# Agent attention and two routed expert layers: the identity matrix is made by another engine

**Profiler page.** How to read it: one execution, slowest core, us unless ns; L and a number is a source line. 1 busy time by engine, 2 the same in 40 slices (tenths; PEclk the granted TensorE clock), 3 DMA queues, 4 the chain that set the end, 5 groups by cost and what they waited for, 6 DMA issues and landing times.

```text
span 1497.1 us, 46659 instructions
## 1 busy us (share of the span) xinstructions
PE 1377.2 (92%) x14154; PEld 1070.5 (72%) x14155; DVE 1072.5 (72%) x4254; ACT 879.4 (59%) x2431; POOL 564.9 (38%) x611
## 2 busy tenths in 40 slices
PE   7889798887699999999999999889999999999995
PEld 5888687776467676767767677667777777677764
DVE  2349999888788888888888887665555555555553
ACT  3456555554467777767777676545555555555553
POOL 1004567656533333333333333233343333333333
PEclk8999898887799999999999999999999999999997
DMA  4765474332232222221212111121111111111110
GB/s 124 207 209 175 127 221 130 105 105 84 65 120 58 58 71 64 63 71 52 71 57 58 43 55 50 38 100 48 49 48 51 44 44 49 44 48 49 48 51 25
DMA packets 78475, 118.99 MB, mean 79 GB/s; under 512 B 12927, under 2 KB 44393, under 8 KB 78393
## 3 DMA queue, kind: packets, MB, share of 16 engines
q1 hardware_dynamic: 58553, 74.01, 17.2%
q0 software_dynamic: 19840, 43.99, 9.0%
HBM read 77.59 MB, written 41.01 MB: 79 GB/s over the span
## 4 chain that ended last, share of the span: by engine, by line
PE 48%; DVE 31%; issue 11%; ACT 4%; DVEq 3%; DMA 1%; POOL 1%; ACTq 0%; SPq 0%; POOLq 0%
PE ps L1812 7%; PE ps L1813 7%; PE ps L1814 7%; PE ps L1794 7%; PE ps L1796 6%; PE ps L1795 6%; DVE arena L1441 5%; PE ps L1593 2%; PE ps L1739 2%; DVE arena L1350 2%; DVEq L1354 1%; PE ps L1618 1%; DVE W L1111 1%; DVE W L911 1%; DVE wsc L879 1%
## 5 line engine op out<-in xcount | busy, mean ns | idle before, releaser
L782 ACT ACTIVATE arena<-ps 128x512 f16<-128x512 f32 x736 | 431.0, 599 | 360.5 <-PE ps L1796 353.3
L1441 DVE SCALAR_TENSOR_TENSOR arena<-ps,arena 128x512 f16<-128x512 f32 x736 | 494.6, 687 | 199.8 <-ACT arena L782 187.7
L1812 PE MATMUL ps<-W,arena 128*128 x2944 | 539.8, 222 | 19.1 <-DVE arena L1441 10.3
L1813 PE MATMUL ps<-W,arena 128*128 x2944 | 538.6, 222 | 0.0
L1814 PE MATMUL ps<-W,arena 128*128 x2944 | 538.4, 222 | 0.0
L1812 PEld LDWEIGHTS ps<-W,arena 128*128 128x128 f16 x2944 | 289.2, 98 | 96.6 <-issue 38.5
L1813 PEld LDWEIGHTS ps<-W,arena 128*128 128x128 f16 x2944 | 289.2, 98 | 60.3 <-issue 0.6
L574 POOL DMA_INDIRECT sorted<-arena,posi x184 | 179.7, 977 | 339.6 <-DVE posi L1004 290.7
L574 POOL DMA_INDIRECT out<-arena,posi x184 | 178.7, 971 | 332.6 <-DVE posi L1385 280.8
L1814 PEld LDWEIGHTS ps<-W,arena 128*128 128x128 f16 x2944 | 289.5, 98 | 0.0
L1794 PE MATMUL ps<-arena,W 128*128 128x512 f16 x736 | 281.3, 382 | 7.3 <-issue 4.6
(11 more groups left out here) (250 smaller groups left out, 2073.9 us busy)
## 6 DMA issues: line engine op xcount, KB each, us to landing
arena<-sorted SPq DMA_DIRECT2D x96, 260.0 KB, 2.6
W<-in_k SPq DMA_DIRECT2D x28, 384.0 KB, 3.6
W<-in_v SPq DMA_DIRECT2D x28, 384.0 KB, 5.3
W<-in_q SPq DMA_DIRECT2D x28, 384.0 KB, 4.5
wst<-in_moe_w SPq DMA_DIRECT2D x16, 512.0 KB
wst<-in_moe_w POOLq DMA_DIRECT2D x16, 512.0 KB, 4.5
sorted<-padrow SPq DMA_DIRECT2D x18, 260.0 KB, 2.4
sorted<-arena,posi POOLq DMA_INDIRECT x184
```

The source lines that it names most:

```text
L782: act.activation(hh[c], ps[:, c % 4, :], ACT.Relu).then_inc(f.hhi, 1)
L1441: STT(hl[c], ps[:, c % 4, :], 0.0, hh[c], ALU.max, ALU.subtract).then_inc(f.hlo, 1)
L1812: mm(out, hh[c][:, at], wh, start=first, stop=False, skip_group_check=True)
L1813: mm(out, hh[c][:, at], wl, start=False, stop=False, skip_group_check=True)
```

**Timings so far.**

| what | value |
|---|---|
| time, median of 3 | 1497.7 us (1495.5 to 1501.53) |
| the profiled execution: time, span | 1498.7 us, 1497.1 us |
| granted TensorE clock, mean of the span | 0.951 of full |
| PE, PEld busy | 1377.2 us (92%), 1070.5 us (72%) |
| DVE, ACT, POOL busy | 1072.5 (72%), 879.4 (59%), 564.9 us (38%) |
| PE busy from 8 to 17 us | 0.10 us |
| PE busy from 17 to 24 us, granted clock | 6.85 us, 0.52 |
| PE busy from 24 to 38 us, granted clock | 14.00 us, 1.00 |

**Task.**

```python
def _attn_ref(q, k, v, agents):            # q, k, v: (2, 11456, 128); agents: (2, 49, 128)
    scale = 1.0 / np.sqrt(q.shape[-1])
    def sm(a, b):                          # softmax of scale * a @ b^T over the last axis
        ...
    agent_v = sm(agents, k) @ v            # 49 agents read all keys and values
    return sm(q, agents) @ agent_v         # every query reads the 49 agents

# moe, then moe2, over the 22912 tokens: E = 8 experts, F = 1024
expert_idx = np.argmax(logits, axis=1)     # moe: cosine logits over tau; moe2: x @ w_gate
for e in range(E):
    mask = expert_idx == e
    h = np.maximum(x[mask] @ w1[e], 0.0)
    out[mask] = gate_w[mask, None] * (h @ w2[e])
```

**Modification.** A 128-wide row of column numbers is built on VectorE by doubling in a corner of `diff`; a small DMA that ScalarE issues copies one row of it into one column of `wsc2`, a number per partition; VectorE compares the two into the identity. GpSimd's two operations on the identity go. TensorE waits for the identity instead of all constants; its wait for all constants moves ahead of the V stage, and its wait for the copied agents moves behind the second K turn.

```diff
@@ -166,6 +166,7 @@
             used[0] += cols
             return a
 
+        column = diff.rearrange("p s n -> p (s n)")[:, 0:P]
         kring = lend(4 * UT * D).rearrange("p (s k) -> p s k", s=4)
         qring = lend(4 * UT * D).rearrange("p (s k) -> p s k", s=4)
         vring = lend(4 * UT * (D + 1)).rearrange("p (s t k) -> p s t k", s=4, t=UT)
@@ -200,6 +201,7 @@
 
         s_ones = sem("s_ones")
         s_const = sem("s_const")
+        s_column = sem("s_column"); s_partition = sem("s_partition"); s_ident = sem("s_ident")
         s_small = sem("s_small")
         g_max = sem("g_max"); g_all = sem("g_all"); g_unit = sem("g_unit")
         g_tps = sem("g_tps"); g_tsb = sem("g_tsb"); g_ps = sem("g_ps"); g_done = sem("g_done")
@@ -510,7 +512,6 @@
                 pool_own.wait()
 
             pool.memset(ones[:, :], 1.0).then_inc(s_ones, 1)
-            pc(pool.memset(ident[:, :], 0.0))
             pc(pool.memset(upper[:, :], 1.0))
             pc(pool.memset(vring[:, :, :, D:D + 1], 1.0))
             pc(pool.memset(S[HALF:P, (TILES - 1) * A:TILES * A], -1.0e30))
@@ -526,9 +527,6 @@
             pc(pool.iota(ci[:, 16:16 + UT], pattern=[[1, UT]], base=0, channel_multiplier=FULL))
             pc(pool.iota(ci[:, 16 + UT:17 + UT], pattern=[[1, 1]], base=FULL * P, channel_multiplier=1))
             pc(pool.memset(tri8[:, :, :], 1.0))
-            pc(pool.affine_select(out=ident[:, :], in_=ident[:, :], compare_op=ALU.not_equal, fill=1.0,
-                                  base=0, pattern=[[-1, P]], channel_multiplier=1))
-
             pc(pool.affine_select(out=upper[:, :], in_=upper[:, :], compare_op=ALU.is_gt, fill=0.0,
                                   base=0, pattern=[[1, P]], channel_multiplier=-1))
 
@@ -617,6 +615,8 @@
         @block.scalar
         def _(act):
 
+            act.wait_ge(s_column, 1)
+            act.dma_start(wsc2[:, 0:1], column[0:1, :].rearrange("a (p o) -> a p o", o=1)).then_inc(s_partition, 16)
             act.wait_ge(s_esq, 1)
             act.activation(e_s[:, 2:3], e_s[:, 1:2], ACT.Sqrt).then_inc(s_ert, 1)
 
@@ -838,11 +838,19 @@
             ch = Chain(dve, s_dchain)
             TT, TS, RED, STT = dve.tensor_tensor, dve.tensor_scalar, dve.tensor_reduce, dve.scalar_tensor_tensor
 
+            ch(dve.memset(column[:, 0:1], 0.0))
+            ch.wait()
+            for n in (1, 2, 4, 8, 16, 32):
+                ch(TS(column[:, n:2 * n], column[:, 0:n], float(n), None, ALU.add))
+                ch.wait()
+            TS(column[:, 64:128], column[:, 0:64], 64.0, None, ALU.add).then_inc(s_column, 1)
             dve.wait_ge(s_small, 64)
-
             ch(TT(e_sq[:, :], emb[:, :], emb[:, :], ALU.mult))
             ch.wait()
             RED(e_s[:, 1:2], e_sq[:, :], AX.X, ALU.add).then_inc(s_esq, 1)
+            dve.wait_ge(s_column, 1)
+            dve.wait_ge(s_partition, 16)
+            TS(ident[:, :], column, wsc2[:, 0:1], None, ALU.is_equal).then_inc(s_ident, 1)
             dve.wait_ge(s_ert, 1)
             ch(TS(e_s[:, 3:4], e_s[:, 2:3], 1e-6, None, ALU.add))
             ch.wait()
@@ -1550,13 +1558,12 @@
             pe.wait_ge(s_ones, 1)
             warm(5)
             pe.wait_ge(s_small, 64)
-            pe.wait_ge(s_const, 1)
+            pe.wait_ge(s_ident, 1)
             for b in range(B):
                 last = tr(ps[:, 7, b * A:(b + 1) * A], ag[:, b, :], ident[0:A, 0:A])
             last.then_inc(s_agps, 1)
             pe.wait_ge(s_emb, 1)
             tr(ps[:, 6, 0:E], emb[:, :], ident[0:E, 0:E]).then_inc(s_agps, 1)
-            pe.wait_ge(s_agsb, 1)
 
             def ranks(r, bank, done, nt):
 
@@ -1632,10 +1639,13 @@
             for k in range(KH + 1):
                 if k < KH:
                     k_turn(k)
+                if k == 1:
+                    pe.wait_ge(s_agsb, 1)
                 if k >= 1:
                     k_scores(k - 1)
             top_turn(0)
             top_back(0)
+            pe.wait_ge(s_const, 1)
             for v in range(NU):
                 v_sums(v)
```

**Forecast.** The prediction took 9 us of the start as a pure wait of TensorE for GpSimd's constants; 9 us from earlier K turns plus 1 us of clock gave about 10 us less, 1487.5 us, range 1484 to 1492.5.

**After the run.** Change in run time: -0.52%.

The changed kernel takes 1489.32 us (median of six runs, 1485.43 to 1495.44) against 1497.61 us before (six runs, 1495.5 to 1501.53). The ratio is 0.9948 with a 95% interval of 0.9922 to 0.9973: 7.8 us less, from 4.0 to 11.7. The forecast was 1487.5 us with a range of 1484 to 1492.5.

The account below looks back on a forecast made before the run.

Parts of the forecast that it names:

- the small DMA: At the start, beside the K loads: one DMA of 128 four-byte pieces, estimated at 2 to 5 us.
- K turns at 8 to 9 us instead of 17.67, 9 us gained: At the start: TensorE can turn the first K tile at the end of its warm-up, gaining 9 us.
- VectorE's eight steps: At the start: eight small VectorE steps towards the identity, priced with a hand-over at 1.5 to 2 us.
- A microsecond comes back by the clock: First K turns: without TensorE's gap, some of the time lost to the low clock comes back, 1 us.
- The row maxima on VectorE: K stage: still wait until 23.23 for GpSimd's reduction; fifteen units take until about 38 us, before the stage's end at 40.
- The strongest way to the other side: Column's DMA queues behind K loads, reduction delayed, maxima end no earlier: 1498 us, with extra operations 1500; no separate chance given.
- The sum of 10 us: Whole kernel: 9 us from earlier K turns plus 1 us from the clock, about 10 us less, to 1487.5 us.
- the extra operations: The change's added operations: priced only in the strongest way to the other side, where they turn 1498 us into 1500.

Follow-up runs that it names:

- the kernel with the steps alone: Kernel before plus only VectorE's eight steps that build the row of column numbers, which nothing reads; 1495.13 us in one run, beside a run of before of 1495.91.

**Why the prediction was right, and which terms were off.**

**The main cause.** The change gains because TensorE no longer waits for GpSimd's constants. In the kernel before, TensorE's first transposes began at 16.90 us, released by a signal behind all constants, and GpSimd stood idle for 8.52 us of that. With the change they begin at 8.64 us. With this one wait put back and everything else of the change kept they began at 16.69 us and the kernel took 1500.04 us, 1.0020 times the time before (1.0009 to 1.0031). With GpSimd making the identity as before, but first and with a signal of its own, they began at 9.13 us and the kernel took 1489.31 us, beside the changed kernel's 1489.32. VectorE's doubling and the small DMA are one way to an early identity, and the time shows no gain of their own.

**K turns at 8 to 9 us instead of 17.67, 9 us gained.** Nearly: the prediction let TensorE turn its first K tile at the end of its warm-up; it begins at 9.43, 8.24 us earlier. The warm-up had ended at 6.32 us, and TensorE waited 2.33 us more for the identity. The terms that ran long are VectorE's eight steps, 2.3 us (0.98 to 3.28) against 1.5 to 2, and the small DMA, which lay near the upper end of its 2 to 5 us: 4.8 us from issue to landing beside the K loads. The Trainium skill, DMA: Bandwidth & Descriptors, section "Anatomy of one DMA — SWDGE (gpsimd) path", puts the fixed part of a transfer at about 2.0 us on another path; this case's 4.8 us for 512 bytes is over twice that.

**A microsecond comes back by the clock.** The prediction counted 1 us for K turns that no longer start at the low clock. It was 0.82 us: the K stage took 33.18 us instead of 34.00, its first six turns 0.87 us instead of 1.54, and the low clock, which held from 17 to 24 us before (0.52), was over by 15 us. It is not to be counted on: with GpSimd making the identity first the K stage took 34.64 us, the clock being low until 17.47 us. Running 62 instead of 16 warm-up products in the kernel before did not keep the clock either (TensorE stood idle for 2.00 us behind them, and then it was 0.50), and gave 0.9981 of the time before, not the change's 0.9948.

**The row maxima on VectorE just fit.** The prediction saw that they still start behind GpSimd's reduction at 23 us and reckoned that VectorE would make up for it before the K stage ends. Right: released at 23.06 us by GpSimd's reduction, VectorE had caught up at 33.96 us, and the K stage ended at 42.61. The strongest way to the other side, a column held up behind the K loads together with a reduction delayed by the same traffic, came in its first half alone: the column took its 4.8 us, but the reduction came 0.2 us earlier than before.

**The sum of 10 us kept to the end.** The prediction carried what is won at the start unchanged through every later stage. This step failed in part. The V stage starts 9.02 us earlier, but the runs give 7.8 us (4.0 to 11.7). In the two traces the lead is 9.02 us at the V stage, 6.22 us at the first transposes of the experts, 4.26 us at the 37th group of the first expert stage and 3.3 us at the end; the trace after is of the longest of its six runs, so its end may overstate the loss. The sum put the extra operations at nothing behind the start; only the prediction's strongest way to the other side priced them, at 2 us.

Two stretches lose. The mixed stage between V and the experts takes 327.3 us instead of 324.5; over the traces of seven kernels, one each, it takes 326.5 to 327.3 us in the three in which VectorE makes the identity, and 322.1 to 324.5 us in the other four. No experiment says which part of that way costs this. And thirty groups of tokens in the first expert stage's loop take 366.54 us instead of 364.69, with VectorE's subtractions idle for issue for 5.2 instead of 3.7 us and TensorE's first up products waiting 3.1 instead of 0.7 us for them, though no instruction of the loop was changed. With 55 more VectorE steps ahead of it the changed kernel's loop took 364.63 us, which fits a loss that hangs on where VectorE's program stands and does not show it. Both losses are there in the kernel with the wait put back (2.1 and 1.6 us in its trace), which is 3.0 us slower than before. The kernel in which GpSimd makes the identity first begins its V stage 1.6 us later than the changed kernel and yet ends in the same time; its trace has neither loss, which agrees.

**What to carry to other kernels.**

Give an early constant its own signal and make it first: the order in which one engine makes constants, and one signal behind all of them, cost this kernel 8 us of its first 17, and moving one operation up in the list, with a signal of its own, gained as much as a new path over another engine and a DMA. Look for a slow first operation in the list, and put nothing that others wait for behind it. When an edit lies all at the start, compare the later stages of the traces too, and compare them at the same granted clock; a couple of microseconds can come or go there.

**What the runs showed of the hardware that was not expected.**

GpSimd's idle gap ahead of its first iota or selecting operation is 8.29 to 10.37 us in six kernels (8.52 before, 8.55 changed), and 7.45 us where a selecting operation comes first; the memsets ahead of it ran without one. The Trainium skill, GPSIMD Engine Reference, section "Instruction dispatch", says that the first call of a freshly loaded GpSimd kernel pays about 6 us with nothing in the profile; the gaps ahead of the first reduction, 6.04 to 6.62 us, agree with that in size, the ones at the start are longer. No row here shows what is loaded.

A VectorE step can stand still while GpSimd fills memory. The last doubling step, 128 x 64, took 0.72 us in the kernel with the steps alone, beside a memset of GpSimd that ended at 3.25 (timeline):

```profile
2.51 0.74 POOL L520 MEMSET W<- 128x768 f32 x1
2.58 0.72 DVE L847 TENSOR_SCALAR diff<-diff 128x64 f32<-128x64 f32 x1
```

In the changed kernel, with the memset over, it took a third of that:

```profile
3.05 0.23 DVE L846 TENSOR_SCALAR diff<-diff 128x64 f32<-128x64 f32 x1
```

The Trainium skill, SBUF — State Buffer, section "SBUF: two separate sides", describes a pair of ports that a GpSimd operation, or a VectorE operation in a mode that uses two ports, holds alone for a whole instruction. The step's end at 3.30, just behind the memset's, agrees, though no row shows the ports or the mode. In the changed kernel it was the step before it, 128 x 32 at 2.30, that met this memset (2.25 to 2.99): it took 0.72 us, against 0.18 us in the kernel with the steps alone, and so held the column's DMA back by about 0.5 us (an estimate from these two).

With nine instructions more in VectorE's program a loop that begins hundreds of microseconds later took 1.6 to 1.9 us longer, with eight or 64 more it did not, in one trace of each kernel; the cause is not shown. And TensorE's clock fell to 0.50 in the kernel with the long warm-up although TensorE had been idle for only 2.00 us after 15.60 us of products, with a few small transposes behind.
